# Half of a DFT table loaded, the other half written by ScalarE

## What was changed

Rows 64 to 127 of the table equal rows 0 to 63, with the sign of (-1)^j for column j. The table's input has only its first 64 rows now. It is loaded in two transfers, of residues 0 to 2 and 3 to 12, in place of five, and each is issued behind a chunk of x (the first and the second) instead of ahead of it. ScalarE writes the other 64 rows in three parts, the even and the odd columns apart, before its first copy of a bank; TensorE waits for these parts in place of the loads.

```diff
-RESIDUE_CHUNKS = CHUNKS[:-1] + [(FOLDED, NR)]
+HALF = N1 // 2
+TABLE_LOADS = [(0, 3), (3, NR)]
+TABLE_PARTS = [(0, 3), (3, 9), (9, NR)]
+TABLE_NEEDED = [1, 2, 2, 3, 3]
...
-        "c_first": f(first.reshape(N1, NR * 2 * JOWN)),
+        "c_first": f(first[:HALF].reshape(HALF, NR * 2 * JOWN)),
...
-                for c, (lo, hi) in enumerate(RESIDUE_CHUNKS):
-                    sp.dma_start(c_first[:, lo:hi, :], c_first_dram[:, lo:hi, :]).then_inc(first_in[c], 16)
+                for c in range(len(CHUNKS)):
                     load_x(0, c)
+                    if c < len(TABLE_LOADS):
+                        lo, hi = TABLE_LOADS[c]
+                        sp.dma_start(c_first[0:HALF, lo:hi, :], c_first_dram[:, lo:hi, :]).then_inc(first_in[c], 16)
...
+                def complete_table(k):
+
+                    lo, hi = TABLE_PARTS[k]
+                    act.wait_ge(first_in[min(k, 1)], 16)
+                    held, made = (c_first[rows, lo:hi, :].rearrange("p a (o j) -> p (a o) j", o=2) for rows in (slice(0, HALF), slice(HALF, N1)))
+                    nc.scalar.activation(made[:, :, 0:JOWN:2], held[:, :, 0:JOWN:2], ACT.Copy)
+                    nc.scalar.activation(made[:, :, 1:JOWN:2], held[:, :, 1:JOWN:2], ACT.Copy, scale=-1.0).then_inc(table_whole, 1)
+
                 def first_dft():
+                    for k in range(len(TABLE_PARTS)):
+                        complete_table(k)
                     for c in range(len(CHUNKS)):
                         far_out(0, first_pairs, c)
...
                     for c in range(len(CHUNKS)):
-                        pe.wait_ge(first_in[c], 16)
+                        pe.wait_ge(table_whole, TABLE_NEEDED[c])
                         step1(0, first_pairs, c)
```

More of the change, by code:

```diff
@@ L224, in build @@
     third_in = sem("third_in")
-    first_in = [sem(f"first_in_{c}") for c in range(len(CHUNKS))]
+    first_in = [sem(f"first_in_{c}") for c in range(len(TABLE_LOADS))]
+    table_whole = sem("table_whole")
     x_in = [sem(f"x_in_{c}") for c in range(len(CHUNKS))]
```

## The computation

```python
X = np.fft.fft(np.fft.fft(x, axis=1), axis=2).real      # x: 4 x 3072 x 256
xk, xr = mu_k*X + (1-mu_k)*X_prev, mu_r*X + (1-mu_r)*X_prev
v = np.maximum(xk @ w_k, 0)**2 @ w_v                    # 256 -> 1024 -> 256
t = sigmoid(xr @ w_r) * v                               # 12288 tokens
# second stage: expert = argmax(t @ w_gate), at most cap tokens each;
# out = gate * (relu(t @ w1[e]) @ w2[e]), 0 for tokens that found no place
```

## Where the time went without the edit

| What | Before |
|---|---|
| Time, median of 3 runs | 585.71 us (585.43 to 585.9) |
| The profiled execution's own time | 584.71 us |
| Span of its profile | 582.9 us |
| TensorE matmul busy, share of the span | 571.7 us, 98% |
| VectorE busy | 449.8 us, 77% |
| ScalarE busy | 320.9 us, 55% |
| Granted clock of TensorE, mean | 0.999 |

### One profiled run, no edit

How to read it: one execution, slowest core, us unless ns; L and a number is a source line. 1 busy time by engine, 2 the same in 40 slices (tenths; PEclk the granted TensorE clock), 3 DMA queues, 4 the chain that set the end, 5 groups by cost and what they waited for, 6 DMA issues and landing times.

```text
span 582.9 us, 10466 instructions
## 1 busy us (share of the span) xinstructions
PE 571.7 (98%) x3528; PEld 517.4 (89%) x3528; DVE 449.8 (77%) x1140; ACT 320.9 (55%) x718; POOL 95.5 (16%) x101
## 2 busy tenths in 40 slices
PE   8999999999999999999999999999999999999996
PEld 4978888888888899999999999999998999999995
DVE  4689898978777689978998877778887677776672
ACT  2675546453645655654565454656648566675561
POOL 1610302020202002220122020202202222012221
PEclk9999999999999999999999999999999999999999
DMA  8419975251510004401111010016205854355000
GB/s 305 165 52 175 337 286 200 73 184 54 186 60 24 3 1 143 167 11 59 35 38 34 3 31 2 4 31 215 66 1 187 337 184 133 130 186 200 28 29 27
DMA packets 42076, 63.89 MB, mean 110 GB/s; under 512 B 4486, under 2 KB 31703, under 8 KB 42012
## 3 DMA queue, kind: packets, MB, share of 16 engines
q1 hardware_dynamic: 38268, 56.59, 30.5%
q0 software_dynamic: 3744, 6.52, 3.2%
HBM read 40.60 MB, written 26.63 MB: 115 GB/s over the span
## 4 chain that ended last, share of the span: by engine, by line
PE 88%; DVE 5%; issue 2%; ACT 2%; SPq 1%; DMA 1%; POOLq 0%; DVEq 0%; ACTq 0%
PE bank L310 55%; PE bank L1736 7%; PE bank L1492 6%; PE bank L1737 4%; PE bank L1391 3%; PE bank L1403 2%; PE bank L1443 2%; PE bank L1376 2%; PE bank L1453 1%; DMA first_partner<-in_x 1%; PE bank L1683 1%; DVE square L1173 1%; DVE xk_raw L1037 1%; DVE xt L1022 1%; ACT k L831 1%
## 5 line engine op out<-in xcount | busy, mean ns | idle before, releaser
L310 PE MATMUL bank<-k,wv 128*128 128x384 f32 (+1 forms) x768 | 159.0, 357 | 0.0
L310 PEld LDWEIGHTS bank<-k,wv 128*128 128x128 f32 x768 | 137.0, 188 | 11.3
L310 PE MATMUL bank<-xk,wk 128*128 128x384 f32 (+1 forms) x564 | 119.6, 357 | 0.0
L706 POOL DMA_INDIRECT dispatched<-rows,slot x54 | 57.8, 1070 | 344.5 <-DVE slot L1144 332.9
L310 PEld LDWEIGHTS bank<-xk,wk 128*128 128x128 f32 x564 | 100.1, 188 | 7.5
L836 ACT ACTIVATE relu<-bank 128x384 f32<-128x384 f32 (+1 forms) x130 | 68.6, 530 | 68.3 <-PE bank L310 52.6
L1173 DVE TENSOR_TENSOR square<-relu 128x384 f32<-128x384 f32 (+1 forms) x129 | 78.3, 609 | 28.2 <-ACT relu L836 23.4
L831 ACT ACTIVATE k<-square 128x384 fp32r<-128x384 f32 (+1 forms) x129 | 72.3, 561 | 17.1 <-DVE square L1173 16.9
L1168 DVE TENSOR_TENSOR k<-square,k 128x384 fp32r<-128x384 f32 (+1 forms) x128 | 77.2, 603 | 3.5 <-ACT k L831 3.5
L1736 PE MATMUL bank<-down_w,he 128*128 128x512 f32 x184 | 65.8, 399 | 0.0
L1337 DVE SCALAR_TENSOR_TENSOR he<-bank,he 128x384 fp32r<-128x384 f32 x64 | 35.7, 557 | 30.3 <-ACT he L956 29.6
(11 more groups left out here) (160 smaller groups left out, 838.5 us busy)
## 6 DMA issues: line engine op xcount, KB each, us to landing
out_rows<-blank SPq DMA_DIRECT2D x16, 768.0 KB, 4.4
raw_up<-in_moe_w SPq DMA_DIRECT2D x8, 1024.0 KB, 5.3
raw_down<-in_moe_w SPq DMA_DIRECT2D x8, 1024.0 KB, 8.9
got<-dispatched SPq DMA_DIRECT2D x18, 409.5 KB, 3.1
x_area<-in_x SPq DMA_DIRECT2D x12, 384.0 KB, 5.9
y<-in_x SPq DMA_DIRECT2D x9, 384.0 KB, 7.7
dispatched<-blank SPq DMA_DIRECT2D x1, 3276.0 KB, 22.5
first_partner<-in_x SPq DMA_DIRECT2D x3, 384.0 KB, 6.3
```

What stands on the lines that cost most here:

```text
L310: done = nc.tensor.matmul(bank, w, x, start=first and i == 0, stop=last and i == len(terms) - 1)
L706: nc.gpsimd.indirect_dma_start(out=slots_dram, out_offset=bass.IndirectOffsetOnAxis(ap=slot[:, g:g + 1], axis=0), in_=rows[:, g, :], in_of ...
```

## Forecast, written ahead of the run

VectorE's order of work was taken to bound the first 17 us. Its sums start 1.17 us late, 0.75 us of idle time goes, so 0.42 us stay: 586.1 us, range 585.2 to 587.0.

## Timing with the edit

Change in run time: +0.63%.

| What | Before | After |
|---|---|---|
| Time, median of 6 runs | 585.81 us (585.13 to 587.65) | 589.77 us (588.5 to 590.71) |
| Ratio, 95% interval | | 1.0063 [1.0043, 1.0082] |
| The profiled execution's own time | 584.71 us | 588.92 us |
| Span of its profile | 582.9 us | 587.1 us |
| Start of step 2 in it | 17.14 us | 21.40 us |

The kernel became slower by 0.63%, by the medians 3.96 us (a ratio here is estimated from all runs and is not the quotient of the two medians). The forecast was 586.1 us with a range from 585.2 to 587.0. All of the loss is there when step 2 begins: in the traces that start moved by 21.40 - 17.14 = 4.26 us, the span by 587.1 - 582.9 = 4.2 us. So the search can stay in the first 22 us.

The account below looks back on a forecast made before the run.

Parts of the forecast that it names:

- the second load of the table: Transfer in the first 17 us: estimated to reach ScalarE at 9.45, in place of the transfer VectorE got at 9.40.
- the slow side: Slower by over 0.2%, chance 0.16: if strided writes or a load into 64 partitions cost about twice what was taken.
- The last x: Before step 2: with 422 KB less to move, it should land about 1.1 us earlier; VectorE had waited until 14.56.
- Four writes: ScalarE, ahead of its first bank copy: 396, 384, 264 and 256 elements hold it about 1.35 us, to 10.9.
- the copy of 387 elements in a row: ScalarE copy used to price the writes: it lets the next start after 0.39 us and lasts 0.50.
- Both idle times of VectorE: VectorE's waits ahead of chunk 2 (0.54 us) and the last x (0.21 us): both go with x earlier.
- 1.17 us of delay: VectorE's sums of chunk 0 start at 11.45, not 10.28, behind the far bank's copy ending at 11.4.
- TensorE's chunk 1: TensorE before step 2: chunk 1 starts at 10.6, about as before.
- the delay passes on to the end: Behind step 2 the work is dense, so the 0.42 us left over reach the kernel's end.
- the theories: Follow-up explanations of the slow second load: landing in partitions 0 to 63 alone, or its source and shape (64 rows of 5,200 bytes).

## Looking back

### Why the prediction was wrong

The main cause: half a table that lands in partitions 0 to 63 alone takes longer to land than the whole table in 128 partitions. The second load, 325 KB, landed 9.1 us after its issue; sent to partitions 32 to 95 (VectorE then wrote half of the missing rows) it landed after 6.6 us, and with all 128 rows, 650 KB, after 7.2. It kept TensorE's chunk 1 and all of ScalarE's later work waiting. Step 2 began 4.26 us late, about the measured loss of 3.96 us (589.77 us against 585.81), and 2.67 of the 4.26 are the slow load's.

The 4.26 us in parts, by the start of step 2 in one trace of each kernel:

- 0.33 us: the order and the number of the transfers. With the whole table loaded in two transfers behind the first two chunks of x, and nothing else changed, step 2 began at 17.47 in place of 17.14; the time could not be told from that of the kernel before (ratio 1.0008 [0.9992, 1.0024]).
- 1.26 us: ScalarE's writes ahead of its first copy of a bank (18.73 with them, 17.47 without, the whole table loaded in both).
- 2.67 us: the load into the lower half of the partitions, 21.40 against 18.73. Of these, some 0.46 us come through the clock: with TensorE's idle time partly filled by more warm-up products, step 2 began at 20.82, 0.58 us earlier, and 0.12 of that were a load that came at 12.33 and not at 12.45.

Point by point:

- The forecast put the second load of the table where VectorE had got the second chunk of x, at 9.40, because about as many bytes stood ahead of it, and so at 9.45. This step failed. It priced the load by its bytes, at the rate of transfers that go to 128 partitions; it was there at 12.45. The rate fell to 200 and then 148 GB/s, with the DMA engines fully busy. The forecast named a load into 64 partitions that costs about twice as one of two reasons for the slow side, at 0.16, but its sum had no term for it and its range ended at 587.0; it was the case that happened.
- The last x was to land about 1.1 us earlier, for 422 KB less. The reverse came: it landed at 16.1, against 14.5 before. The packets of x shared the slow stretch with those of the table (346 ns for 3,072 bytes, against 121).
- Four writes were to hold ScalarE for about 1.35 us, to 10.9 (9.45 and 1.35 make 10.8). It was 1.67 us, from 12.45 to 14.12, a quarter more. The mechanism was right, the size off: the copy of 387 elements in a row, from which the forecast worked, let the next start after 0.39 us, the write of 396 elements at a step of two after 0.46.
- Both idle times of VectorE, 0.75 us, were to go because x came earlier, so that of 1.17 us of delay 0.42 stay. The waits did go: in the change VectorE never waits for x after chunk 1. But the reason given failed, since x came later and VectorE was later still, and of the 0.75 us only 0.18 came back: the sums of chunk 0 began 4.44 us later than before, at 14.72 and not at 11.45, and step 2 4.26 us later. With more warm-up, which kept the clock up, these were 4.33 and 3.68, so 0.65 came back. Even with the load sent to partitions 32 to 95 they began at 12.23 and step 2 at 18.59, 1.03 us behind the forecast of 17.14 + 0.42 = 17.56, and that kernel took 586.88 us. So with a load at the full rate the forecast would have been about 1 us too low, and the time would still have lain within its range, though near its end.
- TensorE's chunk 1 was to start at 10.6, about as before. It started at 13.49, after 2.96 us of idle time, and the granted clock then averaged 0.54 from 14 to 16 us and 0.61 from 16 to 18, the lower of its two levels for most of that time. The forecast had nothing on that; it follows from the late load.
- That the delay passes on to the end held: 4.26 us at step 2, 4.2 us of span.

What stays open: with 64 rows, even to partitions 32 to 95, chunk 1 of x was paired at 9.34, and with all 128 rows at 8.67, though more bytes were then in flight. 0.38 us of these 0.7 stand already at the issue of that chunk's second half (2.97 against 2.59); where they come from was not tried. The timed intervals of the change and of the runs with the load undone overlap slightly ([1.0043, 1.0082] against [1.0008, 1.0056] to partitions 32 to 95 and [1.0017, 1.0051] with all rows); what separates the theories is the landing in the traces. Three of the ten times to partitions 32 to 95 lie at 588.96 to 590.67 us, as high as the change's, at a lower mean granted clock; no trace shows what happened in them. And chunk 0's products were through at 9.66 with the change, while ScalarE copied their far bank only at 14.12, behind all its writes; an order in which that copy stands ahead of the writes from the second load was not run.

### What to carry to other kernels

Price a load by the partitions that it lands in, not by its bytes alone: 325 KB into partitions 0 to 63, in packets of 5,200 bytes, took 9.1 us here, 650 KB into all 128 took 7.2, and the loads to all partitions in the same queue were slowed as well. If half of a tensor can be had by a copy on the chip, choose the half so that it spans both sides of partition 64 (32 to 95 was the one tried), and look at what the copying engine has to do next: its 1.67 us of writes stood ahead of the copy that VectorE was waiting for. And where a kernel's opening is bound by the order of work, fewer bytes need not pay: with the load undone the kernel was still slower than before (1.0032 to partitions 32 to 95, 1.0034 with all rows and the writes), because VectorE's first sums waited for a copy that stood behind the writes.

### What the runs showed of the hardware

- 64 partitions are not always slow: the 5,200-byte packets took 394 ns (median) into partitions 0 to 63 and 200 ns into partitions 32 to 95, as into all 128.
- In the slow stretch the DMA engines counted as fully busy (1.05 and 1.00) at 200 and 148 GB/s, where the kernel before moved 366 and 401: a busy share does not tell a transfer that flows from one that is held up.
- After 2.96 us without a product, TensorE's granted clock fell to the lower of its two levels (1.2 of 2.4 GHz) once work had come back: twelve products took 2.37 us in place of 1.58. After 1.70 us of idle time, in the trace of the run to partitions 32 to 95, it stayed at 1.00 and the same products took 1.61.
